# Reordering the hand-over from the first attention chunk to the first feed-forward units

**Trace summary.** The page is one execution under the profiler, slowest core; times in us unless marked ns, Lnnn a source line. Parts: engine busy times, 40 slices in busy tenths (PEclk is TensorE's granted clock), DMA queues, the critical chain, the costliest instruction groups (busy, mean ns, idle before and its releaser), DMA issues.

```text
span 555.6 us, 9179 instructions
## 1 busy us (share of the span) xinstructions
PE 530.8 (96%) x3228; PEld 523.0 (94%) x3228; DVE 282.6 (51%) x515; ACT 343.8 (62%) x726; POOL 347.1 (62%) x285
## 2 busy tenths in 40 slices
PE   1888889999999999999999999999999999999997
PEld 1877879999999999999999999999999999999997
DVE  5788765634359853436563337783334540067400
ACT  3899777746467865548775557775455663366531
POOL 5998979739846656545655654444454566656652
PEclk9999999999999999999999999999999999999999
DMA  8776655565564455443434443334434344434450
GB/s 318 199 235 185 154 182 146 158 204 141 156 186 142 137 139 182 144 134 120 118 102 156 118 117 94 116 108 118 119 102 127 119 133 130 132 114 131 134 144 28
DMA packets 45789, 79.50 MB, mean 143 GB/s; under 512 B 6833, under 2 KB 14385, under 8 KB 45745
## 3 DMA queue, kind: packets, MB, share of 16 engines
q1 hardware_dynamic: 44016, 76.57, 47.3%
q10 hardware_dynamic: 1728, 2.36, 1.1%
HBM read 63.57 MB, written 2.36 MB: 119 GB/s over the span
## 4 chain that ended last, share of the span: by engine, by line
PE 86%; DMA 4%; SPq 3%; ACT 3%; DVE 2%; issue 2%; POOL 0%; ACTq 0%; DVEq 0%
PE banks L986 69%; PE banks L916 5%; PE banks L896 3%; PE banks L952 3%; PE banks L902 3%; DMA w_raw<-w 2%; PE banks L945 2%; PE banks L927 1%; ACT prob L486 1%; DMA k_st<-k_raw 1%; DMA k_raw<-k 1%; DVE neg_max L659 1%; PE banks L964 1%; SPq L236 1%; PE banks L954 0%
## 5 line engine op out<-in xcount | busy, mean ns | idle before, releaser
L369 POOL TENSOR_TENSOR w_lo<-w_raw,w_hi 128x512 fp32r<-128x512 f32 x192 | 247.0, 1288 | 190.5 <-ACT w_hi L529 190.2
L529 ACT CAST w_hi<-w_raw 128x512 fp32r<-128x512 f32 x189 | 117.7, 624 | 49.2 <-PE banks L986 41.3
L986 PE MATMUL banks<-x_lo,w_hi 128*128 128x384 f32 x384 | 129.7, 338 | 1.9 <-DVE g_lo L748 1.2
L986 PE MATMUL banks<-g_lo,w_hi 128*128 128x384 f32 x384 | 129.1, 336 | 0.0
L986 PE MATMUL banks<-x_hi,w_lo 128*128 128x384 f32 x384 | 128.7, 335 | 0.0
L986 PE MATMUL banks<-g_hi,w_lo 128*128 128x384 f32 x384 | 128.6, 335 | 0.0
L986 PE MATMUL banks<-x_hi,w_hi 128*128 128x384 f32 x384 | 128.6, 335 | 0.0
L986 PE MATMUL banks<-g_hi,w_hi 128*128 128x384 f32 x384 | 128.5, 335 | 0.0
L659 DVE TENSOR_REDUCE neg_max<-banks 128x1 f32<-128x576 f32 x72 | 54.2, 753 | 63.5 <-PE banks L902 62.6
L541 ACT ACTIVATE act_buf<-banks 128x384 f32<-128x384 f32 x96 | 47.3, 492 | 56.9 <-PE banks L986 56.5
L986 PEld LDWEIGHTS banks<-x_lo,w_hi 128*128 128x128 f32 x384 | 72.1, 188 | 3.6 <-POOL w_lo L369 1.7
(11 more groups left out here) (83 smaller groups left out, 670.3 us busy)
## 6 DMA issues: line engine op xcount, KB each, us to landing
w_raw<-w SPq DMA_DIRECT2D x192, 256.0 KB, 2.7
q_raw<-q SPq DMA_DIRECT2D x11, 384.0 KB, 3.6
q_one<-q_raw SPq DMA_DIRECT2D x44, 96.0 KB, 2.6
k_raw<-k SPq DMA_DIRECT2D x7, 576.0 KB, 4.8
k_st<-k_raw SPq DMA_DIRECT2D x28, 144.0 KB, 2.4
v_raw<-v SPq DMA_DIRECT2D x8, 320.0 KB, 3.2
out<-act_buf ACTq DMA_DIRECT2D x12, 192.0 KB, 2.9
k_both<-k_st SPq DMA_DIRECT2D x15, 144.0 KB, 3.2
```

The costliest lines, as they stand in the source:

```text
L369: nc.gpsimd.tensor_tensor(w_st[LO][:, slot, :], w_raw[:, slot, :], w_st[HI][:, slot, :].bitcast(F32), ALU.subtract).then_inc(w_lo_done, 1)
L529: nc.scalar.copy(w_st[HI][:, slot, :], w_raw[:, slot, :]).then_inc(w_hi_done, 1)
L986: last = nc.tensor.matmul(dst, w_st[wp][:, slot, m * P:(m + 1) * P], src[xp][:, tile, :], start=start and n == 0, stop=stop and n == 2)
```

**Timings so far.**

| | before |
|---|---|
| median of 3 runs | 557.3 us |
| profiled execution, its own time | 557.37 us |
| its span in the profile | 555.6 us |
| TensorE busy | 530.8 us (96%) |
| VectorE busy | 282.6 us (51%) |
| ScalarE busy | 343.8 us (62%) |
| GpSimd busy | 347.1 us (62%) |
| TensorE busy in 0 to 60 us | 40.72 us |
| TensorE busy in 60 to 70 us | 9.37 us |
| TensorE busy in 70 to 80 us | 8.05 us |
| TensorE busy in 80 to 90 us | 10.00 us |
| granted TensorE clock | 1.00 in every stretch |

**Task.**

```python
q_rot, k_rot = rotate(q), rotate(k)              # (2, 8, 576, 64)
scores = scale * q_rot @ k_rot.T
attn = exp(scores - max(scores))
attn = attn / (sum(attn) + 1e-09)
x = (attn @ v).transpose(0, 2, 1, 3).reshape(1152, 512)
h = x @ moe_w_in                                 # 512 -> 2048
x = (h * (1 / (1 + exp(-h)))) @ moe_w_out        # 2048 -> 512
h = x @ moe2_w_in
g = where(h > 0, h, exp(minimum(h, 0)) - 1)
y = g @ moe2_w_out
```

**Change tried.** In chunk 0's last steps VectorE no longer takes the maximum of tile 24 (head 8) before the probabilities of tiles 22 and 23; that maximum comes after `end_lo`, `invert_sums` and `add_outputs(6)`, and `output_lo(2)` comes last. ScalarE does `output_hi(2)` after the last probabilities and `widen_sums(3)` before the units instead of in unit 0. On TensorE the value products of head 7 come after 9 matmuls of the units instead of 15, with `spread_sums(3)` right behind them. In the units, the high parts of weights 4 and 5 come one step later on ScalarE (steps 2 and 3 instead of 1 and 2, so step 3 has two), the splitting of queries and keys 5 is moved from steps 1 and 2 to 3 and 4 on ScalarE and from step 2 to 4 and 5 on GpSimd, and VectorE's `hidden_lo(1)` comes ahead of the maximum of tile 25 in step 3.

```diff
--- before.py
+++ after.py
@@ -420,8 +420,9 @@
                 if n < 2:
                     pool.wait_ge(scored, QN * (7 + n))
                     nc.gpsimd.memset(q_one[n][:, PADS].bitcast(F32), 0.0).then_inc(pads_zero, 1)
-                if n == 2:
+                if n == 4:
                     queries_lo(5)
+                if n == 5:
                     keys_lo(5)
                 if i % 2 == 0:
                     if j == 5 and p < 8:
@@ -599,11 +600,13 @@
                 elif p:
                     if t == 0:
                         widen_sums(p - 1)
-                    if t == 2:
+                    if t == 2 and i < H - 1:
                         output_hi(p - 1)
             probs_hi(H * QN - 1)
             end_hi(H - 1)
+            output_hi(H // 2 - 2)
             copy_out_lo(H - 2)
+            widen_sums(H // 2 - 1)
             for n in range(ALL_UNITS):
                 i, j = H + n // 8, n % 8
                 p = i // 2
@@ -616,7 +619,10 @@
                     probs_hi(QN * i + tile)
                     if tile in (-1, 2):
                         end_hi(i - 1 if tile < 0 else i)
-                if n + AHEAD < ALL_UNITS:
+
+                if n in (2, 3):
+                    weight_hi(n + AHEAD - 1)
+                if n + AHEAD < ALL_UNITS and n not in (1, 2):
                     weight_hi(n + AHEAD)
                 if n == 0:
                     exp_tile(H * QN)
@@ -624,13 +630,12 @@
                     exp_tile(QN * i + tile + 1)
                 if i % H == 0 and i <= ITERS and j == 0:
                     if n == 0:
-                        widen_sums(p - 1)
                         copy_out_lo(i - 1)
                     output_hi(p - 1)
                 if not beside:
                     continue
-                if n in (1, 2):
-                    (queries_hi if n == 1 else keys_hi)(5)
+                if n in (3, 4):
+                    (queries_hi if n == 3 else keys_hi)(5)
                 if j == 2 and not first:
                     if i % 2 == 0:
                         widen_sums(p - 1)
@@ -792,7 +797,8 @@
             for n in range(H * QN):
                 i, t = n // QN, n % QN
                 p = i // 2
-                max_tile(n + 1)
+                if n < H * QN - 1:
+                    max_tile(n + 1)
                 if n:
                     probs_lo(n - 1)
                 if t == 0 and i:
@@ -805,12 +811,14 @@
                 else:
                     if t == 1 and p:
                         scale_outputs(p - 1)
-                    if t == 2 and p:
+                    if t == 2 and p and i < H - 1:
                         output_lo(p - 1)
             probs_lo(H * QN - 1)
             end_lo(H - 1)
+            invert_sums(H // 2 - 1)
             add_outputs(H - 2)
-            invert_sums(H // 2 - 1)
+            max_tile(H * QN)
+            output_lo(H // 2 - 2)
             for n in range(ALL_UNITS):
                 i, j = H + n // 8, n % 8
                 p = i // 2
@@ -818,9 +826,12 @@
                 first = n % UNITS < 8
                 tile = tile_at(i, j) if beside else None
                 evict_first(n - 1)
+                if n == 3:
+                    evict_lo(n - 2)
                 if tile is not None and tile >= 0 and QN * i + tile + 1 < STEPS:
                     max_tile(QN * i + tile + 1)
-                evict_lo(n - 2)
+                if n != 3:
+                    evict_lo(n - 2)
                 evict_second(n - 1)
                 if i % H == 0 and i <= ITERS and j == 0:
                     if n == 0:
@@ -1037,14 +1048,13 @@
                 start, ahead = UNITS * c, H * (c + 1)
                 if c == 0:
                     hidden_unit(start, range(2))
-                    hidden_unit(start + 1, range(2))
-                    hidden_unit(start + 2, range(1))
+                    hidden_unit(start + 1, range(1))
                     value_products(ahead - 1)
-                    hidden_unit(start + 2, range(1, 2))
-                    hidden_unit(start, range(2, 3))
                     spread_sums(ahead // 2 - 1)
-                    hidden_unit(start + 1, range(2, 3))
-                    hidden_unit(start + 2, range(2, 3))
+                    hidden_unit(start + 1, range(1, 2))
+                    hidden_unit(start + 2, range(2))
+                    for u in range(3):
+                        hidden_unit(start + u, range(2, 3))
                 else:
                     hidden_unit(start, range(1))
                     spread_sums(ahead // 2 - 1)
```

**Forecast.** TensorE was taken to bound the kernel, idling 1.89 us at the hand-over; with 0.3 to 0.5 us returning, unit 6 gains about 1.6 us: 557.3 - 1.6 = 555.7 us, range 555.0 to 557.1.

**Effect.** About level: a run takes 0.21% less time than it did.

The median went from 557.73 us (20 runs of before) to 556.64 us (20 runs, 555.85 to 557.92). The ratio is 0.9979 with a 95% interval of 0.9972 to 0.9986: a gain of about 1.2 us, between 0.8 and 1.6 (the two medians differ by 1.09 us).

The account below looks back on a forecast made before the run.

Parts of the forecast that it names:

- The first gap closes: Hand-over, before products with x[3]: value products of head 7 start about 1.0 us sooner, removing TensorE's 0.72 us idle.
- The second gap closes: Before unit 3: unit 0 done 0.9 us sooner, its last eviction freed from two casts, removing TensorE's 1.17 us idle.
- What comes back: Casts moved into steps 3 and 4 keep ScalarE busy until unit 4's eviction; 0.3 to 0.5 us returns before unit 6.
- The way to a slower time: GpSimd, busy from 80 to 90 us, delivers a low weight late; 3 us of waits give 558.7 us; slower chance 0.07.

**Why the prediction was right in direction and range, and too high on the gain.**

The outcome: 556.64 us, a ratio of 0.9979 [0.9972, 0.9986] and so about 1.2 us faster. The main cause is that x[3], the last input tile of the first weight units, is ready 1.0 us sooner, so that TensorE's wait of 0.72 us for it is gone. This gain comes from the reordering at the end of attention. With the loads of weights 4 to 6 issued ahead of values, queries and keys, that reordering alone took 556.08 us, a ratio of 0.9971 [0.9961, 0.9981]; the kernel before with the same early loads took 557.51 us, 0.9993 [0.9984, 1.0002]. Adding the reordering in the units to the early loads and the first reordering won nothing more (556.43 us).

With the loads where they were, the two halves of the change look as if they worked only together. The first half alone took 558.9 us against 557.7 before, the half in the units alone 557.3, a gain of 0.44 us whose interval reaches 1.0000, and both together won 1.09 us by the medians, 1.8 us more than the sum of the two (-1.16 + 0.44 = -0.72). What the first half alone lost went with TensorE's clock. Of its 12 executions 9 had a mean granted clock of 0.997 and took 558.1 to 560.3 us; the 3 at 1.000 took 556.7 to 557.3 us, by their median 0.9 us less than before. All 110 executions of the other kernels with a clock on record were at 0.999 or 1.000. An estimate from these numbers: 0.3% of 556 us is 1.7 us, out of 2.3 us between the medians of the 9 and the 3. So the second half adds little time of its own; it keeps the first from that loss.

The way to the loss is shown in part. ScalarE's work after unit 0's activation is the cast of weight 4, whose DMA lands when SyncE's list lets it, and in the first half alone unit 0's eviction stood behind that cast: in its profiled execution TensorE waited 1.68 us before unit 3. Two edits take this away, casting the weight behind the eviction (the second half of the change) and issuing its load sooner, and with either all executions (20 and 9) were back at 0.999 or 1.000, the second with a spread of 0.8 us in place of 3.6. The early loads moved the kernel before by 0.3 us only. That the weight came later still in the nine executions and that the longer wait of TensorE let its clock fall is argued, not shown: none of the nine was profiled. The trace of before shows the clock at 0.50, its 1.2 GHz level, only at the program's end (555.0 to 555.5 us), after TensorE's last matmul.

**The first gap closes (predicted: x[3] ready at about 71.0, TensorE's 0.72 us of waiting for it gone).** Right. The value products started at 66.40 instead of 67.25 us, 0.85 us sooner, or 1.04 counted from tile 22, where about 1.0 was reckoned; x[3] was ready at 71.09 instead of 72.10 and no gap was left. With the weights early in both, the half of the change that does this was worth 557.51 - 556.08 = 1.4 us.

**The second gap closes (predicted: TensorE's 1.17 us before unit 3 gone, with unit 0's eviction no longer behind the cast of weight 4 and a query cast).** Nearly: 1.17 us became 0.22. Unit 0's last eviction ended at 74.48 us instead of 76.25.

**What comes back (predicted: 0.3 to 0.5 us before unit 6, with g_lo of unit 3, the eviction that unit 6 waits for, done at 82.4 us).** This is the step that failed, in size. The trace shows 0.33 us before unit 4 and 0.82 before unit 6, with g_lo of unit 3 ending at 83.70, 1.3 us later than reckoned. The prediction let ScalarE's whole list move forward by the 0.9 us by which it started sooner (0.82 measured). A list moves so only if all that it waits for moves too. The cast of weight 4 did not: it waited 1.30 us and began at 75.07, where it had begun at 73.64 before. Behind it stood the evictions of units 1 and 2, the casts of weights 5 and 6, and the casts of queries (0.53 us) and keys (0.72 us). The row with the wait of 0.16 us for this DMA had been used to argue that unit 0's eviction becomes free; the same row says that this entry of the list has no slack, and one landing read from one trace was taken as its time in all. With the whole change and the loads issued early, where nothing waited for weight 4, unit 8's transposes came 26.03 us after those of tile 22, against 27.68 before: 1.65 us sooner in that execution, the size of the predicted gain of 1.6 us; the median of that kernel, 556.43 us, is only 1.3 us under before. The Trainium skill, page "PSUM — Partial Sum Buffer", section "Engine vs sequencer instructions", says that the queues of ScalarE, VectorE and GpSimd are strictly first in, first out. The traces agree: in the changed kernel no ScalarE work passed the cast in its 1.30 us of waiting, though unit 2's last matmul had ended at 73.17 and its activation was next.

How much of the return belongs to the late weight and how much to the casts of queries and keys in front of unit 3's eviction is only partly settled. Early loads alone on the changed kernel gave 556.43 us, with 0.33 us left before unit 6; later casts alone gave 556.15 us, with no wait there. Both differ from 556.64 us by less than the intervals separate, so it is the marks in the traces, of one execution each, and not the times that say that a backlog stays when no weight is late, and that moving the two casts by two steps clears it. The half in the units, alone and without a late weight in its trace, shows the same 0.33 us before unit 6.

**The way to a slower time (predicted: GpSimd delivers the low parts of weights too late).** It did not come: TensorE's marked waits are all for g_lo on VectorE, none for a low weight, with GpSimd busy for all 5.00 us from 80 to 85 and again from 85 to 90. What did make half of the change slower, executions at a lower TensorE clock, was not among the ways that the prediction named.

**The number.** The predicted gain of 1.6 us was taken off 557.3 us, the median of three runs; over 20 runs the kernel before has 557.73. With the measured 1.2 us off 557.3 the time would have been 556.1, with 1.6 us off 557.73 it would also have been 556.1: the miss of 0.94 us is about half the gain and half the base.

Open: what happens in the executions at 0.997 of the kernel with the first half alone. A late weight 4 is the likely start, but that kernel has the same list on SyncE as before, and none of the 44 recorded executions of before was at 0.997. In the traces of that kernel and of the changed one SyncE's issue of keys 6, just ahead of weight 4, took 1.22 and 1.19 us, in the other six 0.38 us. But the profiled execution with the 1.22 us was one at full clock, of 557.34 us.

**What to carry to other kernels.**

When an engine that runs its list in order is made to start sooner, mark each entry of the list that waits for something the change doesn't move, a DMA above all: if that thing comes no sooner, the gain ends there for all that stands behind it. Here a wait of 0.16 us in the profile of before was the sign of one. Move the evictions that TensorE waits for ahead of such an entry, or issue the transfer sooner; here, with only the end of attention reordered, issuing three loads sooner turned a loss of 1.2 us into a gain of 1.8. A cast that is moved out of the way should go past the next tight eviction: in the traces, moving two casts two steps further cleared the 0.33 us before unit 6 that early loads left.

When the times of a kernel spread, look at the granted clock of each execution before explaining the median: here 0.997 against 1.000 parted a loss from a gain, and the one profile, at 1.000, showed nothing of it.

**What the runs showed of the hardware that had not been expected.**

The reordering at the end of attention, without the one in the units, left TensorE's mean granted clock at 0.997 in 9 of 12 executions, which took 558.13 to 560.26 us; the other 3 were at 1.000 and took 556.66 to 557.34 us. Issuing three loads sooner, an edit of SyncE's list alone, left none under 0.999 in 9 executions.

The landing of one transfer that is issued behind larger ones moves between traces by more than the change was worth. From its issue, weight 4 (256 KB) took 5.66 us in before and 6.11 in after, but 4.33 in the kernel with the tail part alone (the reordering at the end of attention), and landed at 73.62, 75.05 and 73.63 us. In the chains of waits of before and then of that kernel:

```profile
67.96 5.66 DMA w_raw<-w
...
69.30 4.33 DMA w_raw<-w
```

The issue of the 576 KB of keys just ahead of it held SyncE for 0.38 us in six traces and 1.19 to 1.22 us in two; before, and then the kernel with the tail part alone:

```profile
67.52 0.38 SPq L216 DMA_DIRECT2D k_raw<-k  x1
...
68.02 1.22 SPq L216 DMA_DIRECT2D k_raw<-k  x1
```

The Trainium skill, page "DMA: Bandwidth & Descriptors", section "Issuing engines are not separate DMA queues", says that DMAs started by ScalarE, SyncE or GpSimd all run on the same 16 DMA engines and interleave. The trace of before fits it, for DMAs of SyncE alone: keys 6, issued at 67.52 us and 5.4 us on its way, was still being moved when weight 4 was, and weight 4 took 5.66 us, where the median weight of the same run took 2.7 us.

A start of attention that no edit touched lay between 60.51 and 61.34 us in the eight traces, so absolute positions of two traces are not to be compared below about 1 us; differences within one trace are.
